# Attention, a gated layer and an ELU layer in one kernel: another order of GpSimd's work at the seam of two attention steps, and transposes of 64 rows with 64 columns

## The diff under test

GpSimd's list gets another order: `scale` of a head's tiles 0, 1 and 2 now stands at the end of that head's own step, tile 3 behind the next step's first `hide`, tile 4 behind `double_k`. `double_k` is for head s+1 in step s and stands before `scale` of tile 4. `cut_v` moves from head s-1 to head s+1 and `cut_v_lo` from head s-2 to head s-1 in step s; both, the two `hide`s of the next head and `add_x` of the next step stand between `scale` of tile 4 and `scale` of tile 0. VectorE takes the sums of head s (`total`) at the end of step s, not behind the first maxima of the next. The lists of ScalarE, VectorE and TensorE are permuted within the step. The last block of queries and keys (64 rows) and block 0 of the probabilities' tile 0 (64 rows) are transposed with 64 rows and 64 columns, not 128 with zeros, and one memset falls away. SyncE's list is the same.

```diff
--- before.py
+++ after.py
@@ -748,7 +748,7 @@
                 if h not in HEADS:
                     return
                 pool.wait_ge(s_khi, h + 1)
-                need(pool, s_mask, QT * h + 1 if h > 0 else 0)
+                need(pool, s_mask, QT * h)
                 nc.gpsimd.tensor_scalar(k2[0:D, h % 2, 0, :], k2[D:2 * D, h % 2, 0, :].bitcast(F32), 1.0, 1.0,
                                         ALU.mult, ALU.mult).then_inc(s_kdup, 1)
                 pool.wait_ge(s_kdup, h + 1)
@@ -822,29 +822,25 @@
                 nc.gpsimd.tensor_scalar(part_slot(c)[:, 0], stage[:, c % 4], 1.0, 1.0, ALU.mult, ALU.mult
                                         ).then_inc(s_ohi, 1)
 
-            pool.wait_ge(s_zero, 5)
+            pool.wait_ge(s_zero, 4)
             for s in STEPS:
-                hide(s - 1, 1)
-                hide(s - 1, 0)
-                cut_v(s - 1)
-                cut_v_lo(s - 2)
+                hide(s, 2)
+                scale(s - 1, 3)
                 for c in CUT_STEP.get(s, []):
                     part_hi(c)
-                if s == 0:
-                    double_k(s)
-                    hide(s, 4)
-                else:
-                    hide(s, 4)
-                    double_k(s)
-                if s in X_STEP:
-                    add_x(*X_STEP[s])
-                hide(s, 3)
-                hide(s, 2)
-                scale(s - 1, 0)
-                scale(s - 1, 1)
-                scale(s - 1, 2)
-                scale(s - 1, 3)
+                hide(s, 1)
+                hide(s, 0)
+                double_k(s + 1)
                 scale(s - 1, 4)
+                cut_v(s + 1)
+                cut_v_lo(s - 1)
+                hide(s + 1, 4)
+                hide(s + 1, 3)
+                if s + 1 in X_STEP:
+                    add_x(*X_STEP[s + 1])
+                scale(s, 0)
+                scale(s, 1)
+                scale(s, 2)
 
 
             pool.wait_ge(s_pv, NH)
@@ -1045,27 +1041,27 @@
                 if s == 0:
                     first_decay()
                 exps(s, 4)
-                early(s - 1, 1)
-                early(s - 1, 2)
                 output(s - 2)
                 pt_hi(s - 1, 1)
                 pt_hi(s - 1, 2)
                 k_hi(s + 1)
-                early(s - 1, 3)
                 early(s - 1, 4)
                 early(s - 1, 5)
                 pt_hi(s - 1, 3)
+                q_hi(s + 1)
+                early(s, 0)
                 exps(s, 3)
-                q_hi(s + 1)
+                exps(s, 2)
                 pt_hi(s - 1, 4)
-                exps(s, 2)
                 exps(s, 1)
                 exps(s, 0)
                 if s == NH - 1:
                     nc.scalar.activation(spare[:, 0:1], ident[:, 0:1], ACT.Sigmoid)
+                early(s, 1)
+                early(s, 2)
+                early(s, 3)
                 if s + 1 in X_STEP:
                     cut_x(*X_STEP[s + 1])
-                early(s, 0)
 
             for ti in range(len(ORDER1)):
                 w = TILES[ORDER1[ti]][1]
@@ -1138,7 +1134,6 @@
                 return nc.vector.tensor_tensor(dst, src, hi_part.bitcast(F32), ALU.subtract)
 
             nc.vector.memset(ones, 1.0).then_inc(s_ones, 1)
-            nc.vector.memset(raw[REST:P, :, 4, :, :], 0.0).then_inc(s_zero, 1)
             nc.vector.memset(rawv[REST:P, :, 0, :], 0.0).then_inc(s_zero, 1)
             nc.vector.memset(k2[D:2 * D, :, 1, :].bitcast(F32), 0.0).then_inc(s_zero, 1)
             nc.vector.memset(probs[:, :, 0:P], 0.0).then_inc(s_zero, 1)
@@ -1260,21 +1255,21 @@
 
             for s in STEPS:
                 maxima(s, 4)
-                total(s - 1)
                 for c in CUT_STEP.get(s - 1, []):
                     part_lo(c)
                 if s in X_STEP:
                     cut_x(*X_STEP[s])
                 maxima(s, 3)
+                pt_lo(s - 1, 1)
                 maxima(s, 2)
-                pt_lo(s - 1, 1)
                 pt_lo(s - 1, 2)
+                maxima(s, 1)
+                pt_lo(s - 1, 3)
                 k_lo(s + 1)
-                pt_lo(s - 1, 3)
-                maxima(s, 1)
+                q_lo(s + 1)
                 maxima(s, 0)
-                q_lo(s + 1)
                 pt_lo(s - 1, 4)
+                total(s)
 
             for ti in range(len(ORDER1)):
                 w = TILES[ORDER1[ti]][1]
@@ -1366,7 +1361,7 @@
         @block.tensor
         def _(pe):
             pe.wait_ge(s_const, 5)
-            pe.wait_ge(s_zero, 5)
+            pe.wait_ge(s_zero, 4)
 
             def qk_turn(h):
 
@@ -1375,8 +1370,9 @@
                 pe.wait_ge(s_raw[h % 3], 64 * (h // 3) + 64)
                 need(pe, s_o, h - 2)
                 for c in range(QT):
-                    both = raw[:, h % 3, c, :, :].rearrange("p a d -> p (a d)")
-                    last = nc.tensor.transpose(flat[:, Q_AT + c * P:Q_AT + (c + 1) * P], both, ident[:, :])
+                    n = P if c < QT - 1 else REST
+                    both = raw[0:n, h % 3, c, :, :].rearrange("p a d -> p (a d)")
+                    last = nc.tensor.transpose(flat[:, Q_AT + c * P:Q_AT + c * P + n], both, ident[0:n, 0:n])
                 last.then_inc(s_qt, 1)
 
             def scores(h, t):
@@ -1409,7 +1405,8 @@
                 need(pe, s_ptlo, {1: TURNS * h, 2: 0, 3: TURNS * h + 1, 4: TURNS * h + 3}[t])
                 if t == 1:
                     pe.wait_ge(s_prob, QT * h + 1)
-                    nc.tensor.transpose(flat[:, t_at(1):t_at(1) + P], probs[:, h % 2, 0:P], ident[:, :])
+                    nc.tensor.transpose(flat[:, t_at(1):t_at(1) + REST], probs[0:REST, h % 2, 0:P],
+                                        ident[0:REST, 0:REST])
                 pe.wait_ge(s_prob, QT * h + t + 1)
                 for kt in range(t + 1):
                     c0 = PCOL[t] + (0 if kt == 0 else START[kt])
@@ -1493,10 +1490,10 @@
                 qk_turn(s + 1)
                 early(s, 0)
                 turn(s - 1, 3)
+                scores(s, 1)
+                scores(s, 0)
                 early(s, 1)
-                scores(s, 1)
                 early(s, 2)
-                scores(s, 0)
                 turn(s - 1, 4)
                 early(s, 3)
                 early(s, 4)
```

## The computation

```python
# 4 x 8 heads, S = 576, D = 64
scores = q @ k.T / 8 + (cum[:, None] - cum[None, :])     # cum = cumsum(log(clip(f, 1e-4, 1)))
attn = softmax(where(causal, scores, -1e9))
x = (attn @ v)                                           # heads side by side: 2304 x 512
x = (sigmoid(x @ w_gate) * (x @ w_val)) @ w_out          # 512 -> 1536 -> 512
x = elu(x @ w2_in) @ w2_out                              # 512 -> 2048 -> 512
```

## Baseline

| | |
|---|---|
| time, median of 3 runs | 1079.73 us (1078.8 to 1080.1) |
| the profiled execution | 1082.57 us, its span 1080.8 us |
| PE busy | 1055.4 us (98%) |
| DVE, ACT, POOL busy | 579.5, 530.1, 399.2 us |
| 130 to 160 us: PE, DVE, ACT, POOL busy | 30.00, 22.85, 23.39, 24.48 us of 30 |
| 40 to 70 us: PE, DVE, ACT, POOL busy | 29.38, 24.16, 23.29, 25.86 us of 30 |
| idle time of PE before 430 us, by releaser | 9.4 us in all, 4.0 of them at the start |

### One profiled run, no edit

One profiled execution on the slowest core, in us unless ns is written; L12 is line 12 of the kernel. 1 busy time (PEld: TensorE's weight loads), 2 busy tenths in 40 slices (PEclk: granted clock), 3 DMA queues, 4 the chain that ended last, 5 costly groups with the idle time before them and its releaser, 6 DMA issues.

```text
span 1080.8 us, 16584 instructions
## 1 busy us (share of the span) xinstructions
PE 1055.4 (98%) x5718; PEld 928.9 (86%) x5718; DVE 579.5 (54%) x1192; ACT 530.1 (49%) x1174; POOL 399.2 (37%) x615
## 2 busy tenths in 40 slices
PE   7999999999999999999999999998998999999998
PEld 6988888888887878888899888998998988888887
DVE  6788777777653643323232244777778764332323
ACT  5777787787772222222222133667666662222222
POOL 4789888777751511000010134544354331000000
PEclk9999999999999999999999999999999999999999
DMA  5777789778743634223130301342333464434423
GB/s 124 180 211 214 159 227 225 198 213 210 201 124 123 211 88 146 69 79 96 49 98 2 117 20 40 98 170 94 132 132 108 148 222 147 137 105 128 136 79 117
DMA packets 148195, 145.36 MB, mean 134 GB/s; under 512 B 66640, under 2 KB 102992, under 8 KB 148112
## 3 DMA queue, kind: packets, MB, share of 16 engines
q1 hardware_dynamic: 147056, 144.04, 46.3%
q10 hardware_dynamic: 1056, 0.26, 0.1%
HBM read 97.00 MB, written 47.26 MB: 133 GB/s over the span
## 4 chain that ended last, share of the span: by engine, by line
PE 82%; DVE 6%; POOL 4%; ACT 3%; issue 2%; DMA 2%; SPq 1%; ACTq 0%; DVEq 0%; POOLq 0%
PE ps L1581 18%; PE ps L1441 16%; PE ps L1443 16%; PE ps L1442 16%; PE ps L1436 4%; PE ps L1417 4%; PE ps L1401 2%; PE ps L1402 2%; DVE wgo L1138 2%; PE ps L1379 2%; PE ps L1454 1%; POOL probs L734 1%; DMA stage<-in_moe_w_out_dram 1%; DVE late_acts L1243 1%; DVE wv L1138 1%
## 5 line engine op out<-in xcount | busy, mean ns | idle before, releaser
L1581 PE MATMUL ps<-wgo,hid 128*128 128x512 f32 x594 | 140.8, 393 | 1.9 <-DVE hid L1138 1.9
L1581 PEld LDWEIGHTS ps<-wgo,hid 128*128 128x128 f32 x594 | 112.5, 190 | 26.0 <-issue 2.2
L1138 DVE TENSOR_TENSOR hid<-xp,hid 128x512 fp32r<-128x512 f32 (+2 forms) x81 | 51.7, 638 | 126.1 <-ACT hid L1036 126.0
L1441 PE MATMUL ps<-acts,wgo 128*128 128x512 f32 (+2 forms) x306 | 110.6, 361 | 4.2 <-DVE late_vbuf L1138 4.2
L1036 ACT CAST hid<-xp 128x512 fp32r<-128x512 f32 (+1 forms) x80 | 46.1, 578 | 137.2 <-PE ps L1581 136.6
L1442 PE MATMUL ps<-acts,wgo 128*128 128x512 f32 (+2 forms) x306 | 110.4, 361 | 0.0
L1443 PE MATMUL ps<-acts,wgo 128*128 128x512 f32 (+2 forms) x306 | 110.3, 361 | 0.0
L1178 DVE CUSTOM_DVE_ANT_0 probs<-ps,decay 128x576 f32<-128x576 f32 (+4 forms) x160 | 74.7, 486 | 59.2 <-PE ps L1402 57.0
L1076 ACT ACTIVATE sig<-ps 128x512 f32<-128x512 f32 (+1 forms) x60 | 33.3, 555 | 142.5 <-PE ps L1443 142.5
L1441 PE MATMUL ps<-acts,wv 128*128 128x512 f32 (+2 forms) x262 | 102.3, 391 | 0.0
L773 POOL TENSOR_TENSOR xp<-xp 128x512 f32<-128x512 f32 (+1 forms) x28 | 35.7, 1276 | 167.2 <-DMA xp<-x_scratch 166.3
(11 more groups left out here) (199 smaller groups left out, 2440.1 us busy)
## 6 DMA issues: line engine op xcount, KB each, us to landing
hidden_scratch<-late_acts SPq DMA_DIRECT2D x96, 192.0 KB, 1.9
decay<-cum_scratch SPq DMA_DIRECT2D x62, 288.0 KB, 4.7
xp<-hidden_scratch SPq DMA_DIRECT2D x64, 256.0 KB, 2.7
xp<-x_scratch SPq DMA_DIRECT2D x48, 256.0 KB, 4.2
x_scratch<-xo SPq DMA_DIRECT2D x64, 144.0 KB, 3.0
val_scratch<-gval SPq DMA_DIRECT2D x36, 256.0 KB, 2.8
vbuf<-val_scratch SPq DMA_DIRECT2D x36, 256.0 KB, 2.7
stage<-in_moe_w_out_dram SPq DMA_DIRECT2D x28, 256.0 KB, 3.8
```

The lines of the kernel that those rows point to most:

```text
L1138: return nc.vector.tensor_tensor(dst, src, hi_part.bitcast(F32), ALU.subtract)
L1441: nc.tensor.matmul(o, w(0), x(0), start=start, stop=False)
L1581: last = nc.tensor.matmul(o, hid[:, n % 2, a, m * P:(m + 1) * P], out2_w(u)[:, lo, :], start=u == 0 and a + lo == 0, stop=u == U2 - 1 and ...
```

## A guess before measuring

It took TensorE to bound attention, without a gap in steps with products. From 1079.7 us, 3.5 us off for transposes and 6 us added for stalls gave 1082.2 us, range 1073 to 1089 us.

## On the chip

The edit cost 4.5% of the run time.

The kernel after takes 1128.25 us (median of 4, 1125.07 to 1129.55) against 1079.51 us before: a ratio of 1.0447, 95% interval 1.0424 to 1.0471, or 48.7 us slower. The profiled execution took 1125.07 us, its span 1123.3 us.

The account below looks back on a forecast made before the run.

Parts of the forecast that it names:

- The failed step: Attention steps adding x, with products: a store holds the value load back, about 1 us stall in six of eight, 6 us.
- stay about as they are: Before step 11: the old stalls where GpSimd adds x, 1.2 us in each of four steps, hardly change.
- counting columns: TensorE transposes: 0.11 us per 128 columns, two per step get half, saving 0.11 us a step, 3.5 us over 32 heads.
- the other moves on TensorE change no sum: TensorE's list: apart from the two narrower transposes per step, reordering leaves its total work unchanged; no time put on it.
- ordinary steps stay just inside their slack: Attention steps without x added: the later GpSimd work still fits in the slack, so no stall is added.
- The strongest way to the other side: Attention: values land early enough or the seam has more slack; 4.8 us x stalls and 3.5 us transposes go, 1072 us.
- early x stalls: Before step 11, TensorE stalls where GpSimd adds x; spreading the scaling might remove them, 4.8 us.

## Looking back

### Why the prediction of slower was right and its range wrong

The kernel became 48.7 us slower, and three things did it. Put on one after the other they cost: the other order alone 13.1 us (1080.5 to 1093.7), the early split of the values on top 25.0 us (to 1118.7), the transposes on top of that 9.5 us (to 1128.3). Steps of such a ladder sum to the whole by themselves; what supports the shares is that they hold in other orders too: the split costs 26.0 us where the transposes are the narrow ones, and the transposes 11.2 us in the kernel before.

The way of the change was forecast right, but partly by luck: of the three things the prediction had one as a loss, one as a gain, and one not at all, and each of the three alone makes the kernel slower.

**The main cause, 25 to 26 of the 48.7 us, is that GpSimd comes to split the values before their load has landed.** The prediction named this mechanism: the load is issued late in SyncE's list, so GpSimd would sit, and the masks, the addition of x and the scalings would follow late. It put the load's landing 2.5 us after GpSimd was ready; 2.1 us per wait were measured. With the split put back by one head alone the kernel took 1102.3 us, 26.0 us less; with the split left early and only the load issued first in the step, 1107.5 us. The failed step is what this lateness costs: 6 us, for "about 1 us of stall in six of the eight x steps with products", where 25.0 us were measured with the old transposes in both kernels. Three things were left out of that term:

- the loop. The late value was put against the old times, as if the rest stood still. In truth late masks make late maxima, those release SyncE's list late, and the value load two heads on is late again. GpSimd waited in 29 of 32 heads, 59.7 us, and not six steps stretched but most: by the early split alone (old transposes with and without it), 14 of the 20 steps between the tenth and the thirtieth head's product with the values were over 0.3 us longer, 222.7 us in all against 206.6. With the narrow transposes too, these steps took 10.5 to 12.7 us, against 9.94 before where no x is added.
- the steps before the value layer's products come in (step 11). They were taken to "stay about as they are"; with the early split, the stretch from the fourth to the tenth head's product took 67.1 us against 62.9 without it.
- the first head. Its split stands ahead of its masks and waits for the very first load: the first product starts at 34.0 us instead of 27.5 in the kernel before, and at 32.5 instead of 27.5 by the split alone. With the load first in each step, this one wait of 5.9 us stayed, and that kernel was 5.2 us slower than the one with the split put back.

**The transposes were forecast at 3.5 us off and cost about 10 us.** The step that failed was counting columns: 0.11 us for 128 columns, so half for 64. The transposes alone, in the kernel before, made it 1091.4 us, 11.2 us slower. The stretch around them grew from 1.44 to 1.96 us a step, where each of the two weight loads of 64 rows came late (0.17 to 0.19 us idle before it), not under the matmul ahead as one of 128 rows does, and the work behind it was late as well. That only the columns count was read from no row: the kernel before has no 64-row load. Whether the rows or the columns are at fault no run separates, and why the load waits is open.

**The rest of the new order was put at nothing ("the other moves on TensorE change no sum", "ordinary steps stay just inside their slack") and cost 13.1 us.** 9.7 us of it are collisions of VectorE with GpSimd, the larger of one kind. VectorE's cut of a weight block (two inputs in SBUF) took 2.85 us while GpSimd was at its scalings, against 0.87 us before, and low parts of the turned probabilities came late behind it. With VectorE's sums moved back behind the first maxima, so that the cut starts before the scalings, the kernel with only the other order went from 1093.7 to 1084.0 us. The Trainium skill states the rule in "SBUF — State Buffer", Who interferes with whom: a VectorE instruction with two SBUF inputs contends with a GpSimd instruction that reads SBUF, and whichever starts first blocks the other. The trace agrees in both directions, and goes further in one point: the loser waited through a whole row of GpSimd's instructions, 2.3 us, not through one. The last 4 us (1084.0 against 1079.8) were not taken apart: steps are 9.4 us instead of 8.93 before step 11 and 10.03 instead of 9.94 after it.

The strongest way to the other side, early x stalls of 4.8 us removed beside the transposes' 3.5 us (put at 1072 us; 1079.7 less both is 1071.4), did not come: even with neither the early split nor the narrow transposes, and with the sums moved back, the same stretch from the fourth to the tenth head took 57.7 us against 57.0.

### What to carry to other kernels

Before work on loaded data is moved a step sooner, look up when its load is issued, not how long it takes, and whether that issue itself hangs on the work that waits for the data: then a small lateness comes round again and again. A smaller shape on TensorE was not cheaper by its columns here; test one such transpose between its real neighbours. And when two engines' lists are shifted against each other, check which of VectorE's two-input instructions now start under a row of GpSimd's.

### What the runs showed of the hardware that was not expected

- A transpose with 64 rows between matmuls of 128 rows: net 0.26 us more each (0.52 us a step for two), though half the columns should have saved 0.055 us. Its weight load itself is no longer than the others (134 to 140 ns).
- VectorE is held up by GpSimd over several instructions, not one: the cut waited through the rest of three scalings, a mask, another scaling and a weight copy, 2.3 us, and was done 0.54 us after the last.
- Even a VectorE instruction on 5 elements per partition suffers: the sums took 0.93 us under GpSimd's addition of x, against 0.17 us.
- In the kernel after, TensorE had no work between 12 and 16 us, behind the first head's late masks, and its granted clock was 0.50, the lower of the two levels (1.2 GHz), from 12 to 24 us; in the kernel before it worked there and had 1.00 throughout. Over the first 30 us the mean was 0.77. What that alone costs was not separated from the 6 us of the late start.
